# Windowed attention, an MLP and a routed MLP in one kernel: p times v as two 64-column products, one for each head

### What does this kernel compute?

```python
# q, k, v: (4, 8, 576, 64) float32
scores = (1.0 / np.sqrt(D)) * np.matmul(q, k.transpose(0, 1, 3, 2))
rel = pos[:, None] - pos[None, :]
scores = np.where((rel >= 0) & (rel < 64), scores, -1000000000.0)
attn = np.exp(scores - np.max(scores, axis=-1, keepdims=True))
attn = attn / (np.sum(attn, axis=-1, keepdims=True) + 1e-09)
x = np.matmul(attn, v)                # -> x of (2304, 512)
...
h = x @ w_in                          # w_in (512, 2048)
x = (h - np.tanh(h)) @ w_out          # w_out (2048, 512)
...
logits = xn @ en.T / tau              # 8 experts, one chosen per token
for e in range(E):
    h = np.maximum(x[mask] @ w1[e], 0.0)
    out[mask] = gate_w[mask, None] * (h @ w2[e])
```

### Which lines change?

The product for one window is written as two, one for each head: 64 stationary columns of `vw`, the 64 columns of `pT` of that head, and the 64x64 diagonal block of the result as output, on partitions 0 to 63 for the first head and 64 to 127 for the second. The off-diagonal blocks are no longer computed. The semaphore still counts once for each group.

```diff
--- before.py
+++ after.py
@@ -1132,8 +1132,10 @@
                 if a == 0:
                     pe.wait_ge(v_loaded[u % 2], loads(u, 4))
                 for v in range(GB):
-                    last = pe.matmul(psO(g)[:, v, :], vw[u % 2][:, GB * a + v, :, :].rearrange("p h d -> p (h d)"), pT[g % 2][:, v, :],
-                                     start=True, stop=True)
+                    for h in range(2):
+                        rows = slice(h * D, (h + 1) * D)
+                        last = pe.matmul(psO(g)[rows, v, rows], vw[u % 2][:, GB * a + v, h, :], pT[g % 2][:, v, rows],
+                                         start=True, stop=True)
                 last.then_inc(attended, 1)
 
             for j in range(FIRST + 5):
```

### What does the profiler show before the change?

The page is one execution under the profiler, slowest core; times in us unless marked ns, Lnnn a source line. Parts: engine busy times, 40 slices in busy tenths (PEclk is TensorE's granted clock), DMA queues, the critical chain, the costliest instruction groups (busy, mean ns, idle before and its releaser), DMA issues. The chain is left out here.

```text
span 893.0 us, 16016 instructions
## 1 busy us (share of the span) xinstructions
PE 831.4 (93%) x4496; PEld 727.1 (81%) x4497; DVE 398.3 (45%) x1205; ACT 362.3 (41%) x880; POOL 201.7 (23%) x288
## 2 busy tenths in 40 slices
PE   3679999999999999999999999668999999999992
PEld 3679998889999989988889999557888888888871
DVE  3436655445444544444443333555435251455412
ACT  2525554333433343334333222515535262555423
POOL 2636651112111211121112001120111111111111
PEclk9879999999999999999999999869999999999996
DMA  5494112211211112112003400116634251655210
GB/s 126 106 277 128 39 45 63 69 26 32 56 55 24 34 41 78 40 27 79 23 1 56 168 2 0 36 37 213 228 124 142 85 182 41 235 212 214 60 38 23
DMA packets 101299, 77.34 MB, mean 87 GB/s; under 512 B 79132, under 2 KB 80289, under 8 KB 101234
## 3 DMA queue, kind: packets, MB, share of 16 engines
q1 hardware_dynamic: 96610, 65.20, 24.7%
q0 software_dynamic: 4624, 11.32, 4.1%
HBM read 142.39 MB, written 11.44 MB: 172 GB/s over the span
## 5 line engine op out<-in xcount | busy, mean ns | idle before, releaser
L1162 PE MATMUL banks<-xh,win_h 128*128 128x384 f32 x384 | 137.4, 358 | 1.8 <-POOL xl L482 1.8
L1164 PE MATMUL banks<-xh,win_l 128*128 128x384 f32 x384 | 130.8, 341 | 0.0
L1163 PE MATMUL banks<-xl,win_h 128*128 128x384 f32 x384 | 130.4, 340 | 0.0
L870 DVE TENSOR_TENSOR gf<-banks,gf 128x384 f32<-128x384 f32 x96 | 53.5, 557 | 157.3 <-ACT gf L652 157.3
L652 ACT ACTIVATE gf<-banks 128x384 f32<-128x384 f32 x96 | 47.2, 491 | 184.2 <-PE banks L1164 184.2
L1162 PE MATMUL banks<-wout_h,gh 128*128 128x512 f32 x288 | 119.1, 414 | 0.0
L1164 PE MATMUL banks<-wout_h,gl 128*128 128x512 f32 x288 | 113.7, 395 | 0.0
L1163 PE MATMUL banks<-wout_l,gh 128*128 128x512 f32 x288 | 112.7, 391 | 0.0
L472 POOL TENSOR_TENSOR sm<-sm,rr 128x384 f32<-128x384 f32 x48 | 41.9, 874 | 305.7 <-DVE rr L821 305.7
L874 DVE TENSOR_TENSOR gl<-gf,gh 128x384 fp32r<-128x384 f32 x96 | 55.1, 574 | 112.7 <-ACT gh L659 108.1
L659 ACT CAST gh<-gf 128x384 fp32r<-128x384 f32 x96 | 49.2, 512 | 128.9 <-PE banks L1164 127.7
(11 more groups left out here) (185 smaller groups left out, 1487.4 us busy)
## 6 DMA issues: line engine op xcount, KB each, us to landing
w1raw<-in_moe_w_dram SPq DMA_DIRECT2D x104, 512.0 KB
w2raw<-in_moe_w_dram SPq DMA_DIRECT2D x104, 512.0 KB
vw<-in_v_dram SPq DMA_DIRECT2D x48, 96.0 KB, 2.7
x_rows<-x SPq DMA_DIRECT2D x6, 768.0 KB, 3.8
wout_raw<-in_moe_w_out_dram SPq DMA_DIRECT2D x4, 1024.0 KB, 6.8
win_raw<-in_moe_w_in_dram SPq DMA_DIRECT2D x3, 1024.0 KB, 8.2
qk<-in_q_dram SPq DMA_DIRECT2D x30, 96.0 KB, 2.7
qk<-in_k_dram SPq DMA_DIRECT2D x30, 96.0 KB, 2.7
```

What stands on the lines that cost most here:

```text
L870: dve.tensor_tensor(gf[c % 2][:], psH[c % 2], gf[c % 2][:], ALU.subtract).then_inc(g_ready, 1)
L1162: pe.matmul(to, sh, mh, start=start, stop=False)
L1163: pe.matmul(to, sh, ml, start=False, stop=False)
L1164: return pe.matmul(to, sl, mh, start=False, stop=stop)
```

### What were the times without the change?

| | |
|---|---|
| median of 3 runs | 893.06 us (890.51 to 893.79) |
| profiled execution, its own time | 894.78 us |
| its span | 893.0 us |
| granted TensorE clock, mean | 0.964 |
| PE busy | 831.4 us (93%), 4496 instructions |
| PEld busy | 727.1 us (81%), 4497 instructions |
| DVE, ACT, POOL busy | 398.3 us, 362.3 us, 201.7 us |

### Faster or slower?

About level: a run takes 0.22% less time than it did.

| | before | after |
|---|---|---|
| median of 20 runs each, us | 893.15 (890.35 to 895.31) | 890.76 (889.21 to 892.61) |
| ratio, with its 95% interval | | 0.9978 [0.9969, 0.9988] |
| span of the profiled execution, us | 893.0 | 888.5 |
| PE busy, us (instructions) | 831.4 (4496) | 826.5 (4784) |
| PEld busy, us (instructions) | 727.1 (4497) | 708.9 (4785) |

The changed kernel is faster by 0.22%. Forecast was 0.7% slower. The two spans differ by 4.5 us, more than the medians do (2.4 us), so a part of what the two traces differ in is not the change.

What follows compares the result with a forecast made beforehand. TensorE alone was taken to bound the kernel from 95 to 482 us. Unchanged pass time plus 0.2 us shape change in 36 groups gave +7 us, 893 to 900, leaned to 899 for slight load overlap; range 888 to 911.

Steps and rivals of the forecast that it cites:

- The pace is set by loading 128 stationary columns: In a group's passes, loading 128 fp32 stationary columns sets about 0.11 us each; halving the moving side alone brings nothing.
- Twelve half passes take about 0.6 us again: In each group, twelve 64-column passes at half the load, 0.05 us each, take about as long as six whole ones.
- the rival: In each group both array halves work side by side, 0.3 us not 0.67; 0.15 us saved, 888 us; over 0.5% faster: 0.17.
- Changing the shape costs 0.2 us a group: Around each group's products, 0.1 us going into the divided array shape and 0.1 us coming out, read from four small transposes.
- The sum, +7 us from 36 groups: In the stretch where TensorE alone sets the time, 36 groups each lose 0.2 us: 893 us becomes 900.
- The groups ahead of the MLP: The first 12 of 48 groups, before or at the stretch's start, stand among waits for other engines; no cost was given.

### Why was the prediction wrong?

**The outcome and its cause.** The kernel is faster by 0.22%, 890.76 us against 893.15. The gain is made by the 8 groups that run ahead of the MLP and not by the 40 among its products. With the two 64-column products in those 8 groups alone, the ratio to the kernel before was 0.998 [0.9966, 0.9995]; with them in the other 40 alone, 1.0004 [0.999, 1.0018]. In the 40 groups the passes, counted by their pace, save 0.32 us and changing the array's shape costs 0.34 us, so the two cancel. Ahead of the MLP the same passes stand on a short chain, often at half the clock: `v` lands, two groups, the MLP starts. There the two groups fell from 2.90 to 1.55 us and the chain from 4.71 to 3.67 us.

**The pace is set by loading 128 stationary columns: right.** With 128 stationary and only 64 moving columns, in twice as many passes, a pass still started every 0.112 us, the same as with 128 moving columns, and the kernel took 920.46 us. The Trainium skill, TensorE: Matmul & The Clock Gate, section "LDWEIGHTS (loading the stationary operand)", has the load's time go by the number of columns, P / 1.2 ns; an estimate from it is 107 ns for 128 columns and 53 for 64. The pace in the traces is near it at the full clock, 112 ns, and about 55 ns for a pass in one half of the array; at the low clock a whole pass starts every 213 ns, and there the measurement decides.

**Twelve half passes take about 0.6 us again: the step that failed.** The prediction halved the load and kept the passes one behind the other. In the trace they start in pairs 7 ns apart, a pair every 0.058 us, and the group's first and last pass are 0.346 us apart instead of 0.555: the two halves of the array load and multiply side by side. By pace, twelve half passes take 0.35 us and not 0.6. With the order changed, so that one head's three windows come first, a pass in one half kept this pace, fewer passes ran side by side, the distance grew to 0.511 us and the kernel took 895.82 us. The load per pass was estimated well (0.05 us forecast, 0.055 measured); that two run at once was left to the rival. The Trainium skill, TensorEngine Tiling (Array Packing), section "Key Properties", says that different tiles can execute weight loads and matmuls in parallel; these traces agree, for fp32 operands and two column tiles.

**Changing the shape costs 0.2 us a group: too low.** Read from four tiny transposes, it was put at 0.1 going in and 0.1 coming out. The steps beside the passes grew by 0.086 going in, 0.121 coming out and 0.024 for the product behind, 0.23 us in all, near that. But the passes do not keep their pace at the edges of the stay: the first pair stands 0.106 us ahead of the second instead of 0.058. Counted by pace, the passes save 0.32 us, and the group is 0.02 us longer all the same, so one stay costs 0.34 us. With the middle window as one whole product, a second stay in each group added the same 0.34 us, and the kernel took 909.76 us. The same page, the Trainium skill, TensorEngine Tiling (Array Packing), section "Key Properties", says that changing the tiling mode drains the engine. The trace agrees, in that no load goes ahead of the last product: before, the group's first load started 0.15 us ahead of its matmul, during the product in front; after the change, 2 ns ahead.

**The sum, +7 us from 36 groups: wrong twice.** 40 groups stand where TensorE is busy throughout, not 36, which would have made it +8. And each costs +0.02 us, not +0.2, since the halves pay 0.32 of the 0.34 us; blocks 1 to 4 of the MLP, with 32 groups, grew by 0.28 us together.

**The rival, 888 us by 0.15 us saved in each group: right in its mechanism, not in its sum.** It had the halves side by side, in 0.3 us in place of 0.67, and by pace the traces show 0.35 in place of 0.67. What it had too small is the change of shape, 0.2 us where a stay costs 0.34. That its 888 us lies near the 890.76 measured is chance, for the 40 groups brought none of it.

**The groups ahead of the MLP: not costed.** The prediction set them aside as standing among waits for other engines. They do, but the last two of them stand behind the last of these waits, for `v`, and nothing but ScalarE and GpSimd is between them and the MLP. At the low clock their twelve whole passes took 2.90 us and the 24 half passes 1.55 us, and the chain up to the MLP 4.71 and 3.67 us; the rest of the saving is lost to ScalarE and GpSimd, which then set the pace. At the full clock, which a second trace of the kernel before had there, the whole passes took 1.58 us, and the chain 3.65 us, as short as with the halves at the low clock. Where the clock fell in the middle of the two groups, the chain was 3.91 us with whole products and 3.40 us with halves. So the change gave 1.0 us on this chain with the low clock all the way, and 0.5 us with the clock falling on the way. Halves at the full clock were not traced there, and no gain at that clock is shown.

**What stays open.** The chain explains up to 1.0 of the 2.4 us by which the medians differ. With only the last two groups ahead of the MLP changed the ratio was 0.9984 [0.9962, 1.0006], which does not tell whether they bring all of the gain. `v` landed at 43.79 and 43.53 us in two traces of the changed kernel and at 44.46 and 44.40 us in two of the kernel before, but at 43.22 us with only the 40 other groups changed, so an earlier landing is not shown to be the change's. Block 0 may hold a part of the gain: the clock was low in some stretch between 54 and 60 us in one of the four traces in which all 8 groups ahead of the MLP were divided throughout, and in all six others. It took 89.3 to 89.7 us in the two traces of the kernel before and the one with only the other 40 groups divided, 89.7 us in one trace of the changed kernel, and 88.2 and 88.0 us in its other trace and in the one with only the 8 groups divided. Ten traces suggest that the change often spares this low stretch; they neither show it nor say why. The experts' stretch cannot be put down to the change: it took from 273.0 to 276.4 us in traces of kernels with the same code there.

### What carries over to other kernels?

An fp32 product with few moving columns is paced by its weight load, and a block-diagonal result with 64-row blocks can be made by two halves of the array at once, at about half the time per block, if neighbouring instructions go to different halves. At the full clock each stay in the divided shape cost 0.34 us, and each window taken as two halves gave 0.11 us back, so it pays only where enough such products stand together: three windows here just broke even. Before writing off work "among waits", follow what stands behind the last of these waits, at the clock that the engine has there.

### What was not expected of the hardware?

- Two divided products of neighbouring instructions start 7 ns apart. With one half's six passes issued ahead of the other's, three steps of the group were still only 4 to 6 ns; as it seems, the second half began after 0.17 us, beside the first.
- The gain by halves is the same share at both clocks: a pair of divided passes starts every 0.107 us and a whole pass every 0.213 us at the low clock, 0.058 and 0.112 us at the full one. So halving the load gives back what the low clock takes: two groups took 1.55 us divided at the low clock, and 1.58 us whole at the full one.
- A stay in the divided shape costs 0.34 us, between short products as between long ones: six pairs in one stay made a group 0.02 us longer than six whole passes, and four pairs in two stays, with two whole passes between them, 0.47 us.
